# Attention's kv product with v's high and low part side by side in one matmul

### What is the reference?

```python
# q, k, v: 8 batches, 8 heads, 576 tokens, head size 64
k_s = np.exp(k - np.max(k, axis=2, keepdims=True))
k_s = k_s / (np.sum(k_s, axis=2, keepdims=True) + 1e-09)
kv = np.einsum('bhsd,bhse->bhde', k_s, v)
attn = np.einsum('bhsd,bhde->bhse', q_s, kv)      # q_s: softmax of q over d
# x: attn as (8, 576, 512)
h = gelu(x @ w_in); u, g = halves of h
x = x + (u * (w_sg @ layernorm(g) * g_ln + b_sg)) @ w_out
# then token mixing of rank 32 and relu(u @ w_ch1) @ w_ch2 with residuals
```

### Which lines change?

For the first four token tiles of a pair, `k_hi` by `v_hi` (130 columns) and `k_hi` by `v_lo` (128 columns) become one matmul of 2 x 130 columns, from a tile `v_both` that holds the two parts, into 260 columns of a PSUM bank. The pair then has 10 matmuls. ScalarE scales the second half of the result into `kv_sum`, VectorE scales the first half and adds it, and `kv_hi` and `kv_lo` are split from `kv_sum` in SBUF. The gate step of VectorE is cut in two so that `kv_inv` stands between, and ScalarE and VectorE take the new operations into their orders. `v` is loaded into the new layout by four transfers instead of three.

```diff
+        def kvp_both(b, p):
+            return psum[:, kv_bank(b, p), 0:2 * (P + 2)].rearrange("p (a n) -> p a n", a=2)
...
                 for j in range(TT):
-                    mm(o, kh[:, j], vh[:, j], start=(j == 0), stop=False, skip_group_check=True)
                     if j < 4:
-                        mm(o[:, 0:P], kh[:, j], vl[:, :, j, :], start=False, stop=False, skip_group_check=True)
+                        mm(kvp_both(b, p), kh[:, j], vb[:, :, j, :], start=(j == 0), stop=False,
+                           skip_group_check=True)
+                    else:
+                        mm(o, kh[:, j], vh[:, j], start=False, stop=False, skip_group_check=True)
                     last = mm(o, kl[:, j], vh[:, j], start=False, stop=(j == 4), skip_group_check=True)
...
+            def kv_a(b, p):                                    # ScalarE
+                act.wait_ge(kinv_ready.sem, kinv_ready.done(b, p))
+                nc.scalar.activation(kv_sum[:, p % 2], kvp_both(b, p)[:, 1, 0:P], ACT.Copy, scale=kinv[:, p:p + 1]
+                                     ).then_inc(kva_ready.sem, 1)
             def kv_h(b, p):
-                act.wait_ge(kinv_ready.sem, kinv_ready.done(b, p))
+                act.wait_ge(kvs_ready.sem, kvs_ready.done(b, p))
...
-                    last = nc.scalar.activation(kv_hi[r, p, r], o[r, r], ACT.Copy, scale=kinv[r, p:p + 1])
+                    last = copy(kv_hi[r, p, r], kv_sum[r, p % 2, r])
...
+            def kv_s(b, p):                                    # VectorE
+                dve.wait_ge(kva_ready.sem, kva_ready.done(b, p))
+                ve.scalar_tensor_tensor(out=kv_sum[:, p % 2], in0=kvp(b, p)[:, 0:P], scalar=kinv[:, p:p + 1],
+                                        in1=kv_sum[:, p % 2], op0=ALU.mult, op1=ALU.add).then_inc(kvs_ready.sem, 1)
             def kv_l(b, p):
-                    last = ve.scalar_tensor_tensor(out=kv_lo[r, p, r], in0=o[r, r], scalar=kinv[r, p:p + 1],
-                                                   in1=kv_hi[r, p, r].bitcast(F32), op0=ALU.mult, op1=ALU.subtract)
+                    last = sub(kv_lo[r, p, r], kv_sum[r, p % 2, r], kv_hi[r, p, r])
...
                 y_h(b, 0)                                      # ScalarE, batch()
                 if not last:
+                    kv_a(n, 2)
+                y_h(b, 1)
+                if not last:
                     kv_h(n, 2)
-                y_h(b, 1)
-                if not last:
                     qT_h(n, 2)
                 y_h(b, 2)
                 if not last:
+                    kv_a(n, 3)
                     qT_h(n, 3)
                     kv_h(n, 3)
...
                 gate_s(b, 1)                                   # VectorE, batch()
                 if not last:
                     kv_inv(n, 0)
+                gate_f(b, 1)
+                if not last:
+                    kv_s(n, 0)
                     kv_l(n, 0)
...
                 y_l(b, 0)
                 if not last:
+                    kv_s(n, 2)
+                y_l(b, 1)
+                if not last:
                     kv_l(n, 2)
-                y_l(b, 1)
-                if not last:
                     qT_l(n, 2)
                 y_l(b, 2)
                 if not last:
                     kv_inv(n, 3)
                     qT_l(n, 3)
+                    kv_s(n, 3)
+                    x_l(n, 0)
                     kv_l(n, 3)
-                    x_l(n, 0)
                 y_l(b, 3)
```

More of the change, by code:

```diff
@@ L147, in fused_block @@
         k_hi, _ = place("k_hi", [P, 2, TT, P], F32R)
-        v_full, o = place("v_full", [P, 2, 2, TT, DH])
-        v_lo, _ = place("v_lo", [P, 2, 2, TT, DH], F32R, o)
-        v_hi, _ = place("v_hi", [P, 2, TT, P + 2], F32R)
+        v_full, o = place("v_full", [P, 2, 2, TT, P + 2])
+        v_both, _ = place("v_both", [P, 2, 2, TT, P + 2], F32R, o)
         q_full, _ = place("q_full", [P, 2, TT, P])
         kmx, _ = place("kmx", [P, 2, P])
+        kv_sum = kmx
         kv_hi, _ = place("kv_hi", [P, PAIRS, P], F32R)
@@ L197, in fused_block @@
         k_hi0, _ = place("k_hi0", [P, 2, TT, P], F32R, y_at + ring_bytes)
[L198 to L202, removed]
+        q_full0, _ = place("q_full0", [P, 2, TT, P], F32, y_at + 2 * ring_bytes)
+        v_full0, _ = place("v_full0", [P, 2, 2, TT, P + 2], F32, y_at + 3 * ring_bytes)
+        v_both0, _ = place("v_both0", [P, 2, 2, TT, P + 2], F32R, y_at + 3 * ring_bytes)
+        assert y_at + 3 * ring_bytes + 4 * 2 * 2 * TT * (P + 2) <= small_at and end4 == at[0]
         end_a = at[0]
@@ L240, in vfull, with vboth, vhi @@
         def vfull(b, p):
-            return (v_full0 if is_early(b, p) else v_full)[:, p % 2]
+            return (v_full0 if is_early(b, p) else v_full)[:, p % 2, 1, :, 0:P]
+        def vboth(b, p):
+            return (v_both0 if is_early(b, p) else v_both)[:, p % 2]
+        def vhi(b, p):
+            return vboth(b, p)[:, 0]
         def vlo(b, p):
-            return (v_lo0 if is_early(b, p) else v_lo)[:, p % 2]
-        def vhi(b, p):
-            return (v_hi0 if is_early(b, p) else v_hi)[:, p % 2]
+            return vboth(b, p)[:, 1, :, 0:P]
         def qfull(b, p):
@@ L268, in fused_block, with kv_bank @@
         kmaxB = psum[:, 6, 2 * P:4 * P].rearrange("p (s n) -> p s n", s=2)
+        def kv_bank(b, p):
+            return 6 if is_early(b, p) and p == 2 else 7
         def kvp(b, p):
-            bank = 6 if is_early(b, p) and p == 2 else 7
-            return psum[:, bank, (p % 2) * 256:(p % 2) * 256 + P + 2]
+            return psum[:, kv_bank(b, p), 0:P + 2]
+        def kvp_both(b, p):
+            return psum[:, kv_bank(b, p), 0:2 * (P + 2)].rearrange("p (a n) -> p a n", a=2)
         def halves(t):
@@ L321, in fused_block @@
         kinv_ready = event("kinv_ready", 4)
+        kva_ready = event("kva_ready", 4)
+        kvs_ready = event("kvs_ready", 4)
         kvh_ready = event("kvh_ready", 4)
@@ L413, in load_v @@
         def load_v(queue, b, p):
-            d, landed = vfull(b, p), (ld_v0 if is_early(b, p) else ld_v)[p % 2]
-            queue.dma_start(d[:, :, 0:4], v[b, 2 * p:2 * p + 2, 0:SM, :].rearrange("h (p j) d -> p h j d", j=4)
-                              ).then_inc(landed, 16)
+            d, landed = by_head(vfull(b, p)), (ld_v0 if is_early(b, p) else ld_v)[p % 2]
+            load_full(queue, d, v, landed, b, p)
             load_rest(queue, d, v, landed, b, p, 2)
@@ L571, in kv @@
                 o = kvp(b, p)
-                kh, kl, vh, vl = khi(b, p), klo(b, p), vhi(b, p), vlo(b, p)
+                kh, kl, vh, vb = khi(b, p), klo(b, p), vhi(b, p), vboth(b, p)
                 for j in range(TT):
-                    mm(o, kh[:, j], vh[:, j], start=(j == 0), stop=False, skip_group_check=True)
                     if j < 4:
-                        mm(o[:, 0:P], kh[:, j], vl[:, :, j, :], start=False, stop=False, skip_group_check=True)
+                        mm(kvp_both(b, p), kh[:, j], vb[:, :, j, :], start=(j == 0), stop=False,
+                           skip_group_check=True)
+                    else:
+                        mm(o, kh[:, j], vh[:, j], start=False, stop=False, skip_group_check=True)
                     last = mm(o, kl[:, j], vh[:, j], start=False, stop=(j == 4), skip_group_check=True)
@@ L949, in v_hi_ @@
             def v_hi_(b, p):
-                wait_pair(act, ld_v, ld_v0, b, p, 3)
-                copy(by_head(vhi(b, p)[:, :, 0:P]), vfull(b, p)).then_inc(vhi_ready.sem, 1)
+                wait_pair(act, ld_v, ld_v0, b, p, 4)
+                copy(vhi(b, p)[:, :, 0:P], vfull(b, p)).then_inc(vhi_ready.sem, 1)
             def v_4(b, p):
                 act.wait_ge(vlo_ready.sem, vlo_ready.done(b, p))
-                copy(vhi(b, p)[SR:P, 4, 0:P].rearrange("p (h d) -> p h d", h=2), vlo(b, p)[SR:P, :, 4, :].bitcast(F32)
+                copy(vhi(b, p)[SR:P, 4, 0:P], vlo(b, p)[SR:P, 4, :].bitcast(F32)
                      ).then_inc(v4_ready.sem, 1)
+            def kv_a(b, p):
+                act.wait_ge(kinv_ready.sem, kinv_ready.done(b, p))
+                nc.scalar.activation(kv_sum[:, p % 2], kvp_both(b, p)[:, 1, 0:P], ACT.Copy, scale=kinv[:, p:p + 1]
+                                     ).then_inc(kva_ready.sem, 1)
             def kv_h(b, p):
-                o = kvp(b, p)
-                act.wait_ge(kinv_ready.sem, kinv_ready.done(b, p))
+                act.wait_ge(kvs_ready.sem, kvs_ready.done(b, p))
                 for h in range(2):
                     r = slice(h * DH, (h + 1) * DH)
-                    last = nc.scalar.activation(kv_hi[r, p, r], o[r, r], ACT.Copy, scale=kinv[r, p:p + 1])
+                    last = copy(kv_hi[r, p, r], kv_sum[r, p % 2, r])
                 last.then_inc(kvh_ready.sem, 1)
@@ L1050, in _ @@
             v_hi_(0, 2)
+            kv_a(0, 0)
             qT_h(0, 0)
@@ L1057, in _ @@
             q_exp(0, 2)
+            kv_a(0, 1)
             k_exp(0, 3)
@@ L1060, in _ @@
             x_h(0, 0)
```

(58 more changed lines are left out.)

### Where does the old version spend its time?

The page is one execution under the profiler, slowest core; times in us unless marked ns, Lnnn a source line. Parts: engine busy times, 40 slices in busy tenths (PEclk is TensorE's granted clock), DMA queues, the critical chain, the costliest instruction groups (busy, mean ns, idle before and its releaser), DMA issues.

```text
span 1490.8 us, 20084 instructions
## 1 busy us (share of the span) xinstructions
PE 1441.6 (97%) x7865; PEld 1262.3 (85%) x7865; DVE 649.2 (44%) x1081; ACT 506.8 (34%) x886; POOL 396.4 (27%) x312
## 2 busy tenths in 40 slices
PE   5899999999999999999999999999999999999997
PEld 5698989999998989897888888888888888888886
DVE  6576868686877777664321111112111121111111
ACT  5555555555545555543211111111111111111111
POOL 6474636364463636423001001010000101001010
PEclk9899999999999999999999999999999999999999
DMA  9313131313122232064000000000000000000001
GB/s 235 67 44 86 36 81 49 80 41 79 58 63 74 53 84 53 32 184 131 0 29 29 28 1 29 29 29 29 13 16 28 28 28 28 28 0 28 0 28 29
DMA packets 134313, 74.05 MB, mean 50 GB/s; under 512 B 103104, under 2 KB 119616, under 8 KB 133248
## 3 DMA queue, kind: packets, MB, share of 16 engines
q1 hardware_dynamic: 130240, 72.49, 17.1%
q10 hardware_dynamic: 4032, 0.98, 0.3%
HBM read 54.57 MB, written 18.87 MB: 49 GB/s over the span
## 4 chain that ended last, share of the span: by engine, by line
PE 73%; DVE 13%; ACT 5%; POOL 5%; issue 3%; ACTq 1%; DVEq 0%; POOLq 0%
PE psum L801 9%; PE psum L803 9%; PE psum L891 9%; PE psum L802 9%; PE psum L893 9%; PE psum L892 9%; PE psum L635 8%; POOL us L1300 2%; POOL q_full L1273 1%; DVE vn_full L1507 1%; DVE tmp_u L1514 1%; PE psum L574 1%; DVE k_full L1416 1%; PE psum L623 1%; PE psum L625 1%
## 5 line engine op out<-in xcount | busy, mean ns | idle before, releaser
L1614 DVE SCALAR_TENSOR_TENSOR hid_lo<-psum,hid_hi 128x512 fp32r<-128x512 f32 x144 | 99.6, 692 | 617.8 <-ACT hid_hi L1109 617.8
L1109 ACT ACTIVATE hid_hi<-psum 128x512 fp32r<-128x512 f32 x144 | 86.1, 598 | 577.2 <-PE psum L803 577.2
L1392 POOL TENSOR_TENSOR oT<-ub_lo,ub_hi 128x512 f32<-128x512 f32 x36 | 46.2, 1317 | 703.4 <-PE psum L906 701.0
L801 PE MATMUL psum<-ub_hi,slab_hi 128*128 128x512 f32 x576 | 227.3, 395 | 0.0
L891 PE MATMUL psum<-hid_hi,slab_hi 128*128 128x512 f32 x576 | 224.2, 389 | 1.1 <-ACT tmp_u L942 1.1
L803 PE MATMUL psum<-ub_hi,slab_lo 128*128 128x512 f32 x576 | 224.5, 390 | 0.0
L893 PE MATMUL psum<-hid_hi,slab_lo 128*128 128x512 f32 x576 | 224.2, 389 | 0.0
L802 PE MATMUL psum<-ub_lo,slab_hi 128*128 128x512 f32 x576 | 224.2, 389 | 0.0
L892 PE MATMUL psum<-hid_lo,slab_hi 128*128 128x512 f32 x576 | 224.1, 389 | 0.0
L891 PEld LDWEIGHTS psum<-hid_hi,slab_hi 128*128 128x128 f32 x576 | 108.1, 188 | 23.8 <-issue 1.3
L803 PEld LDWEIGHTS psum<-ub_hi,slab_lo 128*128 128x128 f32 x576 | 108.1, 188 | 23.0
(11 more groups left out here) (149 smaller groups left out, 2789.6 us busy)
## 6 DMA issues: line engine op xcount, KB each, us to landing
ub_full<-u_scratch SPq DMA_DIRECT2D x9, 1024.0 KB, 5.5
v_full<-in_v SPq DMA_DIRECT2D x32, 256.0 KB, 2.9
u_scratch<-us SPq DMA_DIRECT2D x32, 256.0 KB, 2.1
slab_full<-in_moe_w_ch SPq DMA_DIRECT2D x32, 256.0 KB, 5.4
out_dram<-obuf SPq DMA_DIRECT2D x8, 1024.0 KB, 3.9
k_full<-in_k SPq DMA_DIRECT2D x62, 128.0 KB, 2.7
q_full<-in_q SPq DMA_DIRECT2D x60, 128.0 KB, 2.7
v_full<-in_v SPq DMA_DIRECT2D x64, 32.0 KB, 2.4
```

Source lines behind the costliest of these rows:

```text
L801: mm(o, slab_hi[m][:, 0, wc], ub_hi[s][:, kk], start=(kk == 0), stop=False)
L1109: nc.scalar.activation(hid_hi[:, m % 2], psum[:, 4 + m % 2, :], ACT.Relu).then_inc(hh_ready.sem, 1)
L1614: ve.scalar_tensor_tensor(out=hid_lo[:, m % 2], in0=psum[:, 4 + m % 2, :], scalar=0.0, in1=hid_hi[:, m % 2].bitcast(F32), op0=ALU.max, op1 ...
```

### How long did it take before?

| | |
|---|---|
| median of 3 runs | 1491.47 us (1490.63 to 1492.95) |
| profiled execution | 1492.85 us, span 1490.8 us, granted clock 0.992 |
| TensorE matmul busy | 1441.6 us, 97% of the span, 7865 instructions |
| VectorE busy | 649.2 us, 44%, 1081 instructions |
| ScalarE busy | 506.8 us, 34%, 886 instructions |
| GpSimd busy | 396.4 us, 27%, 312 instructions |
| chain that ended last | PE 73%, DVE 13%, ACT 5%, POOL 5% |

### What happened to the run time?

New time over old: 1.0421, so slower.

The changed kernel takes 1555.32 us (median of 4 runs, 1550.57 to 1557.75) against 1492.19 us (1490.63 to 1492.95): ratio 1.0421, 95% interval 1.0394 to 1.0447. It is 63 us slower. The forecast was 1513 us with a range up to 1521: the side was right, the size three times too small.

The account below looks back on a forecast made before the run. It took TensorE as nearly always busy, with savings counting only if the order of waits allows. The matmuls' 12.8 us were expected partly given back; 22 us lost at the x products, nothing for the start: 1513 us, range 1499 to 1521.

Parts of the forecast that it names:

- The matmul: In the kv product: 0.12 us where two took 0.22; 0.4 us per pair, 12.8 us over 32 pairs if all counted.
- The x products: Behind a batch's fourth pair: they end 3.4 us later for each of 7 batches; 3.2 us a batch taken, 22 us.
- The chain before the next product: Between kv products: two more operations, about 0.3 us each, give the 0.4 us back at a batch's second and fourth pair.
- The clock: TensorE's clock: the prediction has no term for it.
- the start: Ahead of the batches: the prediction took no loss there.

Follow-up runs that it names:

- the kernel with both edits: The changed kernel with the scaled sum written in PSUM and the last kv_lo put back ahead of the first xT_lo on VectorE: 1495.25 us, ratio 1.0027.
- the kernel with the short add: The kernel before with the one matmul and the second half added by one more VectorE operation inside kv_lo, all orders kept: 1488.68 us, ratio 0.9984.

### Why was the prediction right in its direction and wrong in its size?

**The main cause.** The changed kernel is 63 us slower (1555.32 against 1492.19 us) because TensorE stands still at two places, for 3.3 us ahead of the second kv product in six batches and for 2.6 us ahead of the third x product (`q_s` by `kv`) in seven, and its clock is halved behind 12 of these 13 gaps. The first gap is a small VectorE subtraction, kv_lo, that after the change reads both operands from SBUF while GpSimd computes: 2.75 us for two blocks that otherwise take 0.45. The second gap is the order on VectorE, first xT_lo ahead of the last kv_lo. With the sum kept in PSUM, so that kv_lo had one operand there, the kernel took 1516.45 us; with the old order of those two steps alone 1530.43 us; with both 1495.25 us. The two causes, each with the clock behind it, carry 60 of the 63 us.

**The matmul: right.** The prediction took 0.12 us for the matmul of 260 columns and 0.40 us saved per pair. A tile of tokens takes 0.24 us from start to start where it took 0.33. A kernel with the one matmul and the old chain, with the second half left out of the sum, took 1481.88 us against 1491.33, so 9.4 of the 12.8 us count when nothing else changes. In the longer chain they count less: taking the matmul apart there cost 5.5 us.

**The x products: right in mechanism, a little high.** It was forecast that the third x product would wait behind the add, kv_hi, y_hi, xT_hi, xT_lo and kv_lo in turn, and that the x products would end 3.4 us later in each of 7 batches. The trace shows that sequence, with a gap of 2.64 us. The waits in the x products rose by 3.0 us a batch. The order alone, put into the kernel before, made a gap of 1.7 us and took 1505.04 us against 1491.33; with the old order put back into the changed kernel 13.9 of the 24.3 us of waits remained, so the longer chain has its share in them, as forecast.

**The chain before the next product: this is the term that was mis-sized.** The prediction expected the matmul's 0.4 us to be given back at the second and the fourth pair of a batch and no more. It priced the two new operations by half of the old rows, 0.3 us each, and had kv_lo stay at 0.57 us. The new ones were fine (0.37 and 0.34 us). The old one was not: its operand had moved from PSUM to SBUF, and the prediction did not ask who else reads SBUF then. It took 2.75 us, and the wait for kv_lo at the second product grew from 1.1 to 3.3 us where the forecast had it offset by the matmul's 0.4. With the sum kept in PSUM and the chain as long as in the change, that wait was 0.98 us: this rules out the longer chain as the cause of the gap. An unused operation of 64x64 with both operands in SBUF, put into the kernel before, took 1.28 and 1.15 us in that place, beside a kv_lo with an operand in PSUM at 0.27 and 0.29, and brought the whole kernel from 1491.69 to 1530.41 us. The Trainium skill (SBUF — State Buffer, Who interferes with whom) says that a VectorE instruction with two SBUF inputs contends with a GpSimd instruction that reads SBUF, for a read interface that the two share, and that one with at most one SBUF input does not, outside the modes that use two ports. The traces agree in both directions: 1.4 us a block against 0.23.

**The clock: left out altogether, and the largest term.** The mean granted clock fell from 0.992 to 0.965. By those two means, 0.035 of 1553.8 us was lost to it, 54 us, and before 0.008 of 1490.8 us, 12 us: 42 us more. The clock stands at one of two levels, 2.4 or 1.2 GHz. Windows of 4 us show 0.50 and 0.51 right behind one gap of each kind, with TensorE at work, and full clock again a few us later. The halving starts inside or just behind such a gap in 12 of 13 cases. That the gaps bring it was shown by filling them: with 24 and 18 matmuls of no use in the two places the clock rose to 0.988, only three short stretches at the half clock remained in the batches, and the kernel took 1538.53 us, 17 us less, although TensorE had 42 matmuls more to do per batch. The Trainium skill (TensorE: Matmul & The Clock Gate, What's actually happening) describes the half clock as the state of an idle TensorE that activity releases. The trace agrees for these gaps; the kernel before, though, was halved for 3.4 us behind one gap of only 1.03.

**The sum again, from the traces.** Waits for kv_lo rose by 18 us (7.8 to 26.1), those in the x products by 21 us (3.2 to 24.3), and the clock cost 42 us; less 13 us for the matmuls that is 68 us, against 63 measured. The half-clock stretches in the batches overlap the gaps by 8.8 us, of which half, 4 us, is counted twice; that is most of the rest. The prediction had the second of these terms alone, nearly right at 22 us for the x products, took the first as even with the matmul's gain, and lacked the third. It also put nothing for the start, where 5.8 us were lost; with the sum kept in PSUM, and so without the slow kv_lo, 4.9 of them came back. And its own sum was not whole: it gave the matmul's gain back at two of four pairs only, yet subtracted nothing for the other two, 16 times 0.4 or 6.4 us; with them it would have been 1507 us, further from the measured time.

**What became of the gain.** With both causes undone the kernel still took 1495.25 us, 13.4 more than with the one matmul, the old chain and no add (1481.88). So the longer chain used up the matmul's gain by itself, as the prediction had feared at half of the pairs. A version with the one matmul and the add as one VectorE operation inside kv_lo took 1488.68 us, 0.16% less than the kernel before. With the reciprocal of the first pair moved into the middle of the gate step (the changed kernel had it there already), and its kv_hi ahead of g_hi, it took 1479.99 us; the same move without the one matmul 1481.76 us. Here the order was worth more than the matmul.

### What carries over to other kernels?

When a change moves an operand from PSUM to SBUF, look up what GpSimd does at that moment: here an instruction of the same size took six times as long. Price a gap on a busy TensorE with the half clock behind it; here a gap of some 3 us cost about as much again. And before work is taken off the busiest engine, look for the waits it already has: moving one reciprocal and one copy gave 9.9 us, while what the saved matmuls add to that, some 2 us, is not settled.

### What was not expected of the hardware?

- Behind a gap of 1.7 us on TensorE the half clock came in three of seven batches (for 3.4 us each), and behind gaps of 2.6 and 3.3 us in 12 of 13 cases. Behind gaps of 1.0 us in each batch of the kernel with both edits, and of 1.6 us at the second kv product of the kernel with the short add, it did not come. The kernel before had it once, for 3.4 us, 2.3 us behind a gap of 1.03 us, and not behind its other gaps of that size: the length of a gap alone does not settle it.
- Filling TensorE's gaps with matmuls nobody needs made a kernel faster by 17 us of 1555.
- The start flag of a matmul restarts the accumulation of columns that it does not write: of two matmuls that add up side by side in one bank, only the first may carry it.
